# Attention scores: where a tile ends in its PSUM bank, and how its masked corner gets its value

### Which function is being tuned?

```python
scores = scale * np.matmul(q, k.transpose(0, 1, 3, 2))
mask = block_i >= block_j                 # block = position // 64
scores = np.where(mask, scores, -1000000000.0)
scores = scores - np.max(scores, axis=-1, keepdims=True)
attn = np.exp(scores)
attn = attn / (np.sum(attn, axis=-1, keepdims=True) + 1e-09)
return np.matmul(attn, v).astype(np.float32)
# then: h = max(x@w1, x@w2, x@w3) @ w_out; then the routed experts
```

### Which lines change?

Every masked tile now ends at column 512 of its bank. There, rows 0 to 63 of columns 448 to 511 of all four banks are set to the mask's value once, by VectorE, ahead of the loop. The product of a masked tile leaves out its last 64 keys; these get a second product, of the upper 64 query columns of the tile alone, written to rows 64 to 127. The bfloat16 products that added the mask, their two operands and the semaphore go. The tile of 576 keys lies in two banks of 288 columns each, where it was one run of 512 and 64, so its maximum and its exponential read a two-dimensional view.

```diff
-S_COL = [0, 576, 704, 0, 512, 0, 512, 0, 512]
+S_BANK = 512
+S_HALF = SEQ // 2
+S_COL = [0, S_HALF, S_BANK + S_HALF]
+MASK_COL = S_BANK - BLOCK
...
+        def p_like_s(k):
+            return p_tile(k).rearrange("p (b n) -> p b n", b=2) if KEYS[k] == SEQ else p_tile(k)
         def s_tile(g, k):
-            return psS[:, 2 * (g % 2):2 * (g % 2) + 2, :].rearrange("p b n -> p (b n)")[:, S_COL[k]:S_COL[k] + KEYS[k]]
+            if KEYS[k] == SEQ:
+                return psS[:, 0:2, 0:S_HALF]
+            if g == 0:
+                return psS[:, S_COL[k] // S_BANK, S_COL[k] % S_BANK:S_COL[k] % S_BANK + KEYS[k]]
+            return psS[:, 2 * (g % 2) + TILES[k][0], S_BANK - KEYS[k]:S_BANK]
...
-                    act.activation(p_tile(k), s_tile(g, k), ACT.Exp, bias=nmax[t][:, k:k + 1], scale=1.0,
+                    act.activation(p_like_s(k), s_tile(g, k), ACT.Exp, bias=nmax[t][:, k:k + 1], scale=1.0,
...
-                    dve.tensor_reduce(nmax[t][:, k:k + 1], s_tile(g, k), AX.X, ALU.max, negate=True).then_inc(max_done, 1)
+                    dve.tensor_reduce(nmax[t][:, k:k + 1], s_tile(g, k), AX.XY if KEYS[k] == SEQ else AX.X, ALU.max, negate=True).then_inc(max_done, 1)
...
-            dve.memset(mask_rows[:], 0.0).then_inc(bd_zero, 1)
-            dve.memset(mask_vals[:], 0.0).then_inc(bd_zero, 1)
+            dve.memset(psS[0:BLOCK, :, MASK_COL:S_BANK], MASKED).then_inc(bd_zero, 1)
...
-            dve.wait_ge(bd_zero, 6)
-            for h in range(2):
-                dve.memset(mask_rows[HD * h:HD * h + 1, 0:BLOCK], 1.0).then_inc(mask_set, 1)
-                dve.memset(mask_vals[HD * h:HD * h + 1, :], MASKED).then_inc(mask_set, 1)
...
                 for k in GROUPS[0]:      # scores_both
-                    for k0 in range(0, KEYS[k], 512):
-                        k1 = min(k0 + 512, KEYS[k])
-                        col = S_COL[k] + k0
-                        last = pe.matmul(psS[:, col // 512, col % 512:col % 512 + k1 - k0], qbd[t][:, QSLOT[k], :], kd[t][:, k0:k1],
-                                         start=True, stop=True)
+                    if KEYS[k] == SEQ:
+                        for half in range(2):
+                            last = pe.matmul(psS[:, half, 0:S_HALF], qbd[t][:, QSLOT[k], :], kd[t][:, half * S_HALF:(half + 1) * S_HALF],
+                                             start=True, stop=True)
+                    else:
+                        last = pe.matmul(s_tile(0, k), qbd[t][:, QSLOT[k], :], kd[t][:, 0:KEYS[k]], start=True, stop=True)
...
-                    dst = psS[:, 2 * (g % 2) + h, S_COL[k] % 512:S_COL[k] % 512 + KEYS[k]]
-                    pe.matmul(dst, qd[t][half, P * (i - 1):P * i], kd[t][half, 0:KEYS[k]], start=True, stop=False)
-                    places.append((half, dst[:, KEYS[k] - BLOCK:KEYS[k]]))
-                for half, dst in places:
-                    pe.matmul(dst, mask_rows[half, :], mask_vals[half, :], start=False, stop=True).then_inc(s_done, 1)
+                    dst = s_tile(g, k)
+                    pe.matmul(dst[:, 0:KEYS[k] - BLOCK], qd[t][half, P * (i - 1):P * i], kd[t][half, 0:KEYS[k] - BLOCK], start=True, stop=True)
+                    corners.append((dst[BLOCK:P, KEYS[k] - BLOCK:KEYS[k]], qd[t][half, P * i - BLOCK:P * i], kd[t][half, KEYS[k] - BLOCK:KEYS[k]]))
+                for dst, queries, keys in corners:
+                    pe.matmul(dst, queries, keys, start=True, stop=True).then_inc(s_done, 1)
...
-            pe.wait_ge(bd_zero, 6)
-            pe.wait_ge(mask_set, 4)
+            pe.wait_ge(bd_zero, 5)
```

More of the change, by code:

```diff
@@ L162, in build @@
         qd = [sb(f"qd{t}", [P, SEQ - NBOTH * BLOCK], F32, a) for t in range(2)]
-        mask_rows = sb("mask_rows", [P, P], BF16, a)
-        mask_vals = sb("mask_vals", [P, BLOCK], BF16, a)
         wst = sb("wst", [P, WCOLS], F32, a)
@@ L264, in build @@
         bd_zero = sem("bd_zero")
-        mask_set = sem("mask_set")
         k_scaled = sem("k_scaled")
@@ L1291, in scores_both @@
                 for k in GROUPS[0]:
-                    for k0 in range(0, KEYS[k], 512):
-                        k1 = min(k0 + 512, KEYS[k])
-                        col = S_COL[k] + k0
-                        last = pe.matmul(psS[:, col // 512, col % 512:col % 512 + k1 - k0], qbd[t][:, QSLOT[k], :], kd[t][:, k0:k1],
-                                         start=True, stop=True)
+                    if KEYS[k] == SEQ:
[4 more added lines that the diff above has]
+                        last = pe.matmul(s_tile(0, k), qbd[t][:, QSLOT[k], :], kd[t][:, 0:KEYS[k]], start=True, stop=True)
                 last.then_inc(s_done, 1)
             def scores_heads(t, g):
-                places = []
+                corners = []
                 for k in GROUPS[g]:
```

### What did one profiled run look like?

One profiled execution on the slowest core, in us unless ns is written; L12 is line 12 of the kernel. 1 busy time (PEld: TensorE's weight loads), 2 busy tenths in 40 slices (PEclk: granted clock), 3 DMA queues, 4 the chain that ended last, 5 costly groups with the idle time before them and its releaser, 6 DMA issues.

```text
span 594.0 us, 11974 instructions
## 1 busy us (share of the span) xinstructions
PE 571.9 (96%) x3505; PEld 477.1 (80%) x3505; DVE 397.6 (67%) x1111; ACT 242.6 (41%) x612; POOL 255.4 (43%) x291
## 2 busy tenths in 40 slices
PE   7999999999999999999999999999999997999994
PEld 5666666666678999998998999899899975777772
DVE  4687787878772131884687377488549878488881
ACT  4576666757661221112112113111211452477661
POOL 3767767686761210221222023023113331288884
PEclk9999999999999999999999999999999999999997
DMA  5253534435313002002001100200101630799910
GB/s 169 66 153 88 149 109 127 131 108 151 88 45 140 33 1 106 2 1 81 27 0 37 71 0 0 106 0 0 71 36 45 248 116 4 295 411 417 379 37 19
DMA packets 32620, 60.39 MB, mean 102 GB/s; under 512 B 13821, under 2 KB 20093, under 8 KB 29392
## 3 DMA queue, kind: packets, MB, share of 16 engines
q1 hardware_dynamic: 30736, 57.61, 28.0%
q0 software_dynamic: 1856, 2.44, 1.3%
HBM read 50.36 MB, written 11.45 MB: 104 GB/s over the span
## 4 chain that ended last, share of the span: by engine, by line
PE 78%; ACT 6%; DVE 5%; issue 4%; DMA 4%; SPq 1%; DVEq 1%; POOL 0%; ACTq 0%; POOLq 0%
PE psS L1459 38%; PE psT L1504 8%; PE psO L1339 8%; PE psT L1360 7%; PE psS L1295 4%; PE psS L1504 4%; ACT prob L759 4%; PE psS L1306 4%; DVE wL L1151 2%; PE psT L1528 2%; DMA rows<-token_list 2%; DMA raw<-wexp 2%; DVE hid L1166 1%; PE psO L1386 1%; PE psS L1528 1%
## 5 line engine op out<-in xcount | busy, mean ns | idle before, releaser
L1459 PE MATMUL psS<-xsH,WH 128*128 128x384 f32 x432 | 146.0, 338 | 1.2 <-ACT m L825 1.2
L1459 PE MATMUL psS<-xsL,WH 128*128 128x384 f32 x432 | 144.7, 335 | 0.0
L1459 PE MATMUL psS<-xsH,WL 128*128 128x384 f32 x432 | 144.7, 335 | 0.0
L643 POOL TENSOR_TENSOR hL<-hmax,hH 128x384 fp32r<-128x384 f32 x36 | 43.2, 1201 | 210.0 <-ACT hH L829 200.3
L1030 DVE SCALAR_TENSOR_TENSOR dot_junk<-xo,w9b 128x512 bf16<-128x512 f32 x135 | 104.5, 830 | 0.1
L576 POOL TENSOR_SCALAR prob<-prob,rinv 128x576 f32<-128x576 f32 (+2 forms) x144 | 81.3, 582 | 36.5 <-DVE rinv L954 36.5
L959 DVE TENSOR_REDUCE nmax<-psS 128x1 f32<-128x576 f32 (+2 forms) x144 | 66.3, 507 | 25.4 <-PE psS L1295 20.4
L1459 PEld LDWEIGHTS psS<-xsH,WH 128*128 128x128 f32 x432 | 81.2, 188 | 1.6 <-ACT m L825 1.4
L1459 PEld LDWEIGHTS psS<-xsL,WH 128*128 128x128 f32 x432 | 81.2, 188 | 0.2
L1459 PEld LDWEIGHTS psS<-xsH,WL 128*128 128x128 f32 x432 | 81.1, 188 | 0.0
L759 ACT ACTIVATE prob<-psS,nmax 128x576 f32<-128x576 f32 (+2 forms) x144 | 76.6, 547 | 9.5 <-DVE nmax L959 9.5
(11 more groups left out here) (191 smaller groups left out, 894.7 us busy)
## 6 DMA issues: line engine op xcount, KB each, us to landing
raw<-wexp SPq DMA_DIRECT2D x24, 1024.0 KB, 9.9
wst<-wpack SPq DMA_DIRECT2D x16, 384.0 KB, 3.3
kraw<-kT SPq DMA_DIRECT2D x16, 288.0 KB, 3.2
out<-xo SPq DMA_DIRECT2D x18, 256.0 KB, 2.1
x_rows<-xo SPq DMA_DIRECT2D x18, 256.0 KB, 2.3
vd<-v_main SPq DMA_DIRECT2D x16, 256.0 KB, 3.0
qd<-qT SPq DMA_DIRECT2D x16, 192.0 KB, 2.6
w9b<-w SPq DMA_DIRECT2D x1, 2304.0 KB, 8.9
```

Of the source, the lines that this page charges most:

```text
L643: pool.tensor_tensor(hL[:, j, :], hmax[j % 2][:], f32(hH[:, j, :]), ALU.subtract).then_inc(h_lo, 1)
L1459: last = pe.matmul(psS[:, m, 0:TB], w_up(wb, m, kc, j), xb[:, kc, :], start=(kc == 0 and r == 0), stop=(kc == DC - 1 and r == 2))
```

### What were the times without the change?

| what | value |
|---|---|
| median of 3 runs | 593.62 us (593.61 to 596.24) |
| the profiled execution: its time, its span | 595.8 us, 594.0 us |
| mean granted clock of TensorE in it | 0.991 |
| busy over the span: PE, DVE, ACT, POOL | 96%, 67%, 41%, 43% |
| chain that ended last, by engine | PE 78%, ACT 6%, DVE 5%, issue 4%, DMA 4% |
| scores of the single heads, L1306 | 192 instructions, 44.0 us busy |
| one pair in the loop, from scores L1295 to scores L1295 | 10.38 us (79.50 to 89.88 us) |

### What did the forecast say?

TensorE was taken to bound the loop over pairs, busy 19.68 of 20 us. Group 0's saving less the loss in groups 2 and 3 gave 0.05 us per pair, 0.8 us over 16 pairs: 592.8 us, range 590.3 to 596.3.

### Did it help?

The kernel needs nearly the same time, 0.42% more.

The changed kernel takes 597.0 us (median of 20 runs, 595.22 to 598.65), the kernel before 594.34 us beside it (20 runs). The ratio is 1.0042, with an interval of 1.0030 to 1.0053: slower by 2.5 us (1.8 to 3.2). The profiled execution took 596.72 us, its span is 594.9 us.

A forecast was written before the change was run, and what follows sets the result against it.

The forecast's parts named there:

- the price of the corners: Groups 2 and 3 of each pair: added float32 corner products cost 0.04 to 0.05 us per group, 0.09 us for both.
- its strongest way to be wrong: Corners don't overlap between heads or drain the pipeline: 0.15 us on each of groups 2 and 3; over 0.5% slower, chance 0.14.
- the corners of the two heads would not overlap: Groups 2 and 3: corners on a quarter of the array run without overlap, one route to 0.15 us more per group.
- Group 1: Scores beside ScalarE's exponentials of group 0 (1.48 us), which hold up group 2; left out of the sum.
- Group 0: Scores of 576 keys, split 288 and 288 instead of 512 and 64: fewer short instructions, about 0.08 us saved per pair.
- VectorE's copy: Behind group 2: said to hold up the last transposes already, and to be delayed by later maxima of group 1.
- The memsets: Ahead of the loop: said to run beside the first loads and give nothing.

### Why was the prediction wrong?

The forecast was a small gain, 592.8 us, from a saving of 0.05 us in each pair of heads. The measured change is a loss: 597.0 us, ratio 1.0042 (1.0030 to 1.0053), with each pair going from 10.38 to 10.52 us.

**The main cause.** The corner product works on 64 by 64 of the array, the main product ahead of it on 64 by 128. With that switch of tile size in the middle of a group, the corner's weight load is no longer hidden behind the main product. It begins 0.74 us after the main loads, only 0.08 us ahead of the main product's modelled end; when corners of the main product's own tile size were used instead, it began after 0.37 us. A corner takes 0.26 us in the chain of waits, where the mask product took 0.03; the main product, shorter by 64 keys, gives back 0.10 to 0.11. That leaves 0.12 to 0.13 us in each of two groups on the chain, 0.25 us a pair, against 0.11 gained in group 0. Putting an idle product of 64 columns, whose result nobody reads, behind the mask products of the kernel before shows the price by itself: 0.02 us in the chain in their tile size, 0.14 us in 64 by 64; a pair took 10.43 and 10.67 us. The Trainium skill, page "TensorEngine Tiling (Array Packing)", section Key Properties, says that changing the tiling mode, and not just the tile, drains TensorE. The traces here agree, with about 0.1 us for each such switch.

**The step that failed** is the price of the corners, "0.04 to 0.05 us for each group", on which groups 2 and 3 were to come out "near +0.03 us" together. It counted the new weight loads, and that a short corner cannot hide the load behind it; it had nothing in it for the switch ahead of the corner. Measured, a corner added 0.15 to 0.16 us to its group beyond the columns that it took from the main product, and groups 2 and 3 came out at +0.25 us together. The prediction named a drain as its strongest way to be wrong, with 0.15 us in each of groups 2 and 3 and 597 us, but put only a chance of 0.14 on a loss of over 0.5%. That mechanism came about; that its 597 us came out too is in part luck. It reckoned with 0.22 us net in each of 16 pairs from 593.6 us; measured are 0.14 us in each of 13 steps, and some 0.7 us outside them, from 594.3 us. The other thing that it feared, that the corners of the two heads would not overlap, did not come about: four instructions load in 0.20 us where one load alone takes 0.13.

**Group 1** was left out of the sum because it lies beside ScalarE's exponentials. That stretch had little room: TensorE sat idle for 0.16 us in it, and the corners of group 1 took nearly all of that. The stretch took 2.03 us through ScalarE and has become 2.06 through group 1 on TensorE, so group 1's own increase of 0.12 us cost 0.03 us a pair. TensorE's busy time in the loop went from 19.68 to 19.94 of 20 us, and the wait for ScalarE is off the chain.

**Group 0** came out the way that was forecast and a little larger: 0.08 us for 288 and 288 columns in place of 512 and 64, 0.11 measured in the chain, and 0.11 a pair with this part of the change made alone (10.27 us). The reason given, that short instructions of 64 columns cost extra, was not tested by itself.

**VectorE's copy** was feared as a second way for the corners to cost time, on the reading that it already held up the last transposes. That reading was wrong: in the kernel before, these start 0.13 us after the mask products, as do the transposes behind group 1, although the copy that each waits for ends 0.05 us ahead of the last ones and 0.18 us ahead of those. In the changed kernel the chain of waits holds no copy either.

**The memsets** ahead of the loop were expected to give nothing, and no run prices them. The loop's 13 steps with 0.14 us more make 1.8 us of the 2.5 us (1.8 to 3.2). The rest is not broken down.

**The change can pay** once no switch falls inside a group. With each masked tile computed on 64 by 64 from its first product to its last, the upper 64 queries against all keys and the lower 64 against all but 64, there is no corner product, and the kernel took 591.57 us, ratio 0.9953 (0.9934 to 0.9972), 10.22 us a pair.

### What carries over to other kernels?

Before adding a small matmul between large ones, compare its rows and columns of the array with its neighbours'. In these runs a product of the same tile size had its weights loaded behind the one ahead and cost 0.02 us (bfloat16) or 0.17 us (float32) in the chain for 64 columns; one on 64 by 64 behind products on 64 by 128 cost 0.14 and 0.26 us, about 0.1 us more each time. When part of a tile must be left out, splitting the whole product into equal tiles was better here than cutting off a corner in another size: 0.9953 against 1.0042 of the time before. And a resource that is busy 98% of a stretch has no slack to put a new term into; what "lies beside" the chain is only free up to the wait that the trace shows, here 0.16 us.

### What did the runs show that was not expected?

- A switch of tile size has a price that the added instruction's own duration does not show. With an idle bfloat16 product of 64 columns put behind the mask products of the kernel before, that product lasts 0.21 us on 64 by 64 and 0.19 us on 64 by 128, but starts 0.12 us and 0.03 us behind the mask product, and the time from the mask product to the transposes is 0.27 and 0.15 us.
- Float32 products on four tiles of 64 by 64 lose no time against two tiles of 64 by 128: with every masked tile computed on 64 by 64, the scores of group 3, eight instructions of 192 and 256 columns, take 0.59 us in the chain, where four instructions of 256 columns on 64 by 128 took 0.63 us in the kernel before.
- A wait that a profile names need not be one: the row of the last transposes' weight load names VectorE's copy as what ended 0.34 us of idle time, but the transposes behind group 1, for which a copy ends 0.18 us ahead and not 0.05, start just as long after their mask products (0.13 us).
